# Windowed attention with an MLP: the set-up before the first softmax, and the place of the first key-projection unit

### Which function is being tuned?

```python
def _attn_ref(q, k, v, n_global, n_local):
    B, H, S, D = q.shape                       # 2, 8, 768, 64; n_global 8, n_local 96
    scores = (1.0 / np.sqrt(D)) * np.matmul(q, k.transpose(0, 1, 3, 2))
    rel = np.arange(S)[:, None] - np.arange(S)[None, :]
    is_global = np.arange(S)[None, :] < int(n_global)
    is_local = (rel >= 0) & (rel < int(n_local))
    keep = is_global | is_local
    dist = np.where(is_global & ~is_local, float(n_local), np.abs(rel).astype(np.float32))
    slopes = 2.0 ** (-8.0 * (np.arange(H, dtype=np.float32) + 1) / H)
    scores = scores + (-slopes[:, None, None] * dist[None, :, :])[None]
    scores = np.where(keep, scores, -1000000000.0)
    a = np.exp(scores - np.max(scores, axis=-1, keepdims=True))
    a = a / (np.sum(a, axis=-1, keepdims=True) + 1e-09)
    return np.matmul(a, v).astype(np.float32)

def _moe_ref(x, mu_k, mu_r, w_k, w_v, w_r):    # x: (2, 768, 512)
    x_prev = np.concatenate([np.zeros((B, 1, D), np.float32), x[:, :-1, :]], axis=1)
    xk = mu_k * x + (1.0 - mu_k) * x_prev
    xr = mu_r * x + (1.0 - mu_r) * x_prev
    k = np.maximum(xk @ w_k, 0.0)
    r = 1.0 / (1.0 + np.exp(-(xr @ w_r)))
    return (r * (k * k @ w_v)).astype(np.float32)

def _moe2_ref(x, g_ln, w_ch1, w_ch2):
    xn = (x - x.mean(-1, keepdims=True)) / np.sqrt(x.var(-1, keepdims=True) + 1e-06) * g_ln
    return x + np.maximum(xn @ w_ch1, 0.0) @ w_ch2
```

### Which lines change?

The load of n_global goes to the queue of SP, ahead of the first cell, and n_local stays alone on ScalarE's; the loads of mu_k, mu_r and g_ln move from ScalarE's queue to SP's, after cell 5. The distance masks use the low word of the counts at once; the joining of the two words moves to the flag, in step 2. One of the two maxima that build the distance moves ahead of the wait for the counts. ScalarE makes the first pair of tables of the kind "odd". TensorE turns the identity 16 times before the first scores. Unit 0 of the first key projection is cut into two halves, at the start of steps 24 and 25; ScalarE's weight conversions move a step forward (14, 17, 20 to 13, 16, 19), and GpSimd's subtractions for units 0 and 1 move into steps 16 and 19. (In `pe_half` the body of `pe_krc`'s loop is unchanged.)

```diff
-        C_DIST, C_EVEN, C_ALL = 21, 25, 30
+        C_DIST, C_EVEN, C_ALL = 18, 22, 30
...
-        MIX_AT, WEIGHTS_AFTER, WEIGHTS_AT = (12, 15, 18, 21), (8, 11, 14), (14, 17, 20)
+        WARM = 16
+        MIX_AT, WEIGHTS_AFTER, WEIGHTS_AT, LOW_AT = (12, 15, 18, 21), (8, 11, 14), (13, 16, 19), (16, 19)
...
-        TABLES = [("first", 0), ("odd", 0), ("first", 1), ("odd", 1), ("first", 2), ("odd", 2), ("first", 3), ("odd", 3),
+        TABLES = [("first", 0), ("first", 1), ("odd", 1), ("first", 2), ("odd", 2), ("first", 3), ("odd", 3),
                   ("even", 0), ("even", 1), ("even", 2), ("even", 3)]
+
+        def table_scale(h):
+            return -2.0 ** (-8.0 * (h + 1) / H) * D ** 0.5
...
+            sp.dma_start(counts_i[:, 0:2], n_global.bitcast(I32).partition_broadcast(P)).then_inc(d_counts, 16)
             for c in range(CELLS):
                 load_cell(sp, c)
+                if c == 5:
+                    for dst, src in ((muk, mu_k), (mur, mu_r), (gln, g_ln)):
+                        sp.dma_start(dst[:, :], src.rearrange("(c p) -> p c", p=P), allow_slow_non_contiguous=True).then_inc(d_const, 16)
                 if c in WEIGHTS_AFTER:
...
                     pool_spread(po, c - 1)
+                if c in LOW_AT:
+                    pool_weights(po, LOW_AT.index(c))
             pool_spread(po, CELLS - 1)
             po.wait_ge(spread, CELLS)
-            pool_weights(po, 0)
-            pool_weights(po, 1)
...
-        def pe_krc(pe, u):
+        def pe_half(pe, u, ft):
             kind, i, blk = UNITS[u]
             hi, lo = whi[u % NW], wlo[u % 2]
-            for ft in range(2):
...
+            return ins
+        def pe_krc(pe, u):
+            pe_half(pe, u, 0).then_inc(g_full, 1)
+            pe_half(pe, u, 1).then_inc(unit, 1)
...
+            for _ in range(WARM):
+                pe.transpose(bank[:, O_BANK[1], 0:P], ident[:, :], ident[:, :])
             for i in range(STEPS):
                 if i == 6:
                     chosen = load_flag(pe)
                 if i < CELLS:
                     pe_scores(pe, i)
+                if i == CELLS:
+                    pe.wait_ge(top, 4 * CELLS - 3)
+                    pe_half(pe, 0, 0).then_inc(g_full, 1)
+                elif i == CELLS + 1:
+                    pe.wait_ge(top, 4 * CELLS - 2)
+                    pe_half(pe, 0, 1).then_inc(unit, 1)
                 if 0 <= i - 2 < CELLS:
                     pe_weighted(pe, i - 2)
                 if 0 <= i - 1 < CELLS:
...
+            pe.wait_ge(top, 4 * CELLS)
+            for u in range(1, NU):
                 kind, i, blk = UNITS[u]
                 if kind == "y":
                     pe_y(pe, u)
                 elif kind == "v":
                     pe_v(pe, u)
                 else:
-                    if u == 0:
-                        pe.wait_ge(top, 4 * CELLS)
...
+        def act_table(ac):
+            ac.wait_ge(const, C_DIST)
+            for h in range(2):
+                ac.activation(table["odd"][:, h, :], dist[:, :], ACT.Copy, scale=table_scale(h)).then_inc(tab_act, 1)
+
         def scalar(ac):
-            ac.dma_start(counts_i[:, 0:2], n_global.bitcast(I32).partition_broadcast(P)).then_inc(d_counts, 16)
             ac.dma_start(counts_i[:, 2:4], n_local.bitcast(I32).partition_broadcast(P)).then_inc(d_counts, 16)
-            for dst, src in ((muk, mu_k), (mur, mu_r), (gln, g_ln)):
-                ac.dma_start(dst[:, :], src.rearrange("(c p) -> p c", p=P), allow_slow_non_contiguous=True).then_inc(d_const, 16)
+            act_table(ac)
...
+                if (kind, hp) == ("odd", 0):
+                    ve.wait_ge(tab_act, 2)
+                else:
+                    ve.wait_ge(tab, 2 * TABLES.index((kind, hp)) + 2)
...
+            ve.wait_ge(const, 9)
+            ve.tensor_tensor(m_a[:, :], rel[:, :], m_a[:, :], ALU.max).then_inc(const, 1)
             ve.wait_ge(d_counts, 32)
             ve.tensor_copy(words[:, :, :].rearrange("p n w -> p (n w)"), counts_i[:, :]).then_inc(const, 1)
-            ve.wait_ge(const, 10)
-            ve.tensor_scalar(carry[:, :].unsqueeze(2), words[:, :, 0:1], 0.0, 2.0 ** 32, ALU.is_lt, ALU.mult).then_inc(const, 1)
             ve.wait_ge(const, 11)
-            ve.scalar_tensor_tensor(carry[:, :].unsqueeze(2), words[:, :, 1:2], 2.0 ** 32, carry[:, :].unsqueeze(2), ALU.mult, ALU.add).then_inc(const, 1)
+            ve.tensor_scalar(m_b[:, :], rel[:, :], low_loc[:, :], NEG_DIST, ALU.is_ge, ALU.mult).then_inc(const, 1)
+            ve.tensor_scalar(m_c[:, 0:P], m_c[:, 0:P], low_glob[:, :], NEG_DIST, ALU.is_ge, ALU.mult).then_inc(const, 1)
             ve.wait_ge(const, 12)
-            ve.tensor_tensor(numbers[:, :].unsqueeze(2), words[:, :, 0:1], carry[:, :].unsqueeze(2), ALU.add).then_inc(const, 1)
+            ve.tensor_tensor(dist[:, G:WG], m_a[:, :], m_b[:, :], ALU.max).then_inc(const, 1)
             ve.wait_ge(const, 13)
-            ve.tensor_scalar(m_b[:, :], rel[:, :], n_loc[:, :], NEG_DIST, ALU.is_ge, ALU.mult).then_inc(const, 1)
-            ve.tensor_scalar(m_c[:, 0:P], m_c[:, 0:P], n_glob[:, :], NEG_DIST, ALU.is_ge, ALU.mult).then_inc(const, 1)
-            ve.wait_ge(const, 14)
-            ve.tensor_tensor(m_b[:, :], m_a[:, :], m_b[:, :], ALU.max).then_inc(const, 1)
+            ve.tensor_scalar(glob_d[:, :], m_c[:, 0:P], low_loc[:, :], None, ALU.max).then_inc(const, 1)
             ve.wait_ge(const, 15)
-            ve.tensor_scalar(glob_d[:, :], m_c[:, 0:P], n_loc[:, :], None, ALU.max).then_inc(const, 1)
-            ve.wait_ge(const, 16)
-            ve.tensor_tensor(dist[:, G:WG], rel[:, :], m_b[:, :], ALU.max).then_inc(const, 1)
-            ve.wait_ge(const, 17)
             ve.tensor_copy(dist[:, 0:G], glob_d[:, 0:G]).then_inc(const, 1)
-            ve.wait_ge(const, 18)
             own = dist[:, G + L:WG]
             ve.tensor_tensor(dist_first[:, 0:P - L], own[:, 0:P - L], glob_d[:, 0:P - L], ALU.min).then_inc(const, 1)
             ve.tensor_tensor(dist_first[:, P + G:WG], own[:, P - L:P], glob_d[:, P - L:P], ALU.min).then_inc(const, 1)
             dve_table(ve, 0)
-            dve_table(ve, 1)
...
+            lo, hi, up = words[:, :, 0:1], words[:, :, 1:2], carry[:, :].unsqueeze(2)
+            ve.tensor_scalar(up, lo, 0.0, 2.0 ** 32, ALU.is_lt, ALU.mult).then_inc(const, 1)
+            ve.wait_ge(const, C_EVEN + 1)
+            ve.scalar_tensor_tensor(up, hi, 2.0 ** 32, up, ALU.mult, ALU.add).then_inc(const, 1)
+            ve.wait_ge(const, C_EVEN + 2)
+            ve.tensor_tensor(numbers[:, :].unsqueeze(2), lo, up, ALU.add).then_inc(const, 1)
+            ve.wait_ge(const, C_EVEN + 3)
...
+        def dve_one_less(ve):
             ve.wait_ge(d_const, 48)
             for one, mu in ((omk, muk), (omr, mur)):
                 ve.tensor_scalar(one[:, :], mu[:, :], -1.0, 1.0, ALU.mult, ALU.add).then_inc(om_done, 1)
...
-                for n in (2 + 2 * i, 3 + 2 * i):
+                for n in (1 + 2 * i, 2 + 2 * i):
...
+                elif i == 10:
+                    dve_one_less(ve)
```

More of the change, by code:

```diff
@@ L61, in windowed_attention_mlp @@
         n_glob, n_loc = numbers[:, 0:1], numbers[:, 1:2]
+        low_glob, low_loc = words[:, 0, 0:1], words[:, 1, 0:1]
         bank = ctx.enter_context(nc.psum_tensor("bank", [P, 8, 512], F32))
@@ L116, in flat @@
             return a.rearrange("p b n -> p (b n)")
-        pool_const, const, tab, om_done = (sem(n) for n in ("pool_const", "const", "tab", "om_done"))
+        pool_const, const, tab, tab_act, om_done = (sem(n) for n in ("pool_const", "const", "tab", "tab_act", "om_done"))
         d_const, d_counts = sem("d_const"), sem("d_counts")
@@ L207, in windowed_attention_mlp @@
         GEN_MIX = GEN_START + B * NP * NT * GEN_PASS
-        GEN_END = GEN_MIX + 4 * C
+        GEN_END = GEN_MIX + 4 * C + 1
         def load_flag(eng):
@@ L275, in general_tensor @@
             passes(pe, body)
+            pe.wait_ge(chain, GEN_MIX + 4 * C)
+            pe_half(pe, 0, 0)
+            pe_half(pe, 0, 1).then_inc(chain, 1)
         def general_vector(ve):
@@ L496, in pe_bank_free @@
                     pe.wait_ge(xc, C * (blk + 1))
-        def pe_krc(pe, u):
+        def pe_half(pe, u, ft):
             kind, i, blk = UNITS[u]
             hi, lo = whi[u % NW], wlo[u % 2]
-            for ft in range(2):
[L502 to L527, removed]
-                else:
-                    ins.then_inc(unit, 1)
@@ new lines, in pe_half @@
+            use = G_USE[(kind, blk, 2 * i + ft)]
+            o = g_bank(use)
+            if ft == 0:
+                pe.wait_ge(w_hi, u + 1)
+            pe_bank_free(pe, use)
+            for c in range(C):
+                a = slice(c * 256 + ft * P, c * 256 + (ft + 1) * P)
+                n = c + C * (kind == "r")
+                if kind == "c":
+                    pe.wait_ge(z_hi_done, C * blk + c + 1)
+                    pe.matmul(o, hi[:, a], z_hi[:, c, :], start=c == 0, stop=False, skip_group_check=True)
```

(27 more changed lines are left out.)

### What does the profiler show before the change?

How to read it: one execution, slowest core, us unless ns; L and a number is a source line. 1 busy time by engine, 2 the same in 40 slices (tenths; PEclk the granted TensorE clock), 3 DMA queues, 4 the chain that set the end, 5 groups by cost and what they waited for, 6 DMA issues and landing times.

```text
span 549.6 us, 7642 instructions
## 1 busy us (share of the span) xinstructions
PE 528.4 (96%) x2760; PEld 426.5 (78%) x2760; DVE 225.1 (41%) x551; ACT 262.4 (48%) x518; POOL 205.5 (37%) x138
## 2 busy tenths in 40 slices
PE   3999887999999999999999999999999999999997
PEld 2778666888887888888888878888888888888885
DVE  5977676470786223210028961332344012421002
ACT  3788888484686444522117755445233213533110
POOL 1211111544443443444434335344343443444431
PEclk9999999999999999999999999999999999999999
DMA  5357441332322322323234322322423325223212
GB/s 173 114 189 234 144 119 48 93 101 83 109 78 78 113 78 81 111 79 113 77 115 153 117 76 78 114 78 76 116 76 80 112 78 190 79 80 112 77 39 76
DMA packets 51735, 56.85 MB, mean 103 GB/s; under 512 B 4081, under 2 KB 40945, under 8 KB 51697
## 3 DMA queue, kind: packets, MB, share of 16 engines
q1 hardware_dynamic: 48096, 53.19, 31.4%
q10 hardware_dynamic: 3600, 3.16, 1.7%
HBM read 53.19 MB, written 3.15 MB: 103 GB/s over the span
## 4 chain that ended last, share of the span: by engine, by line
PE 87%; ACT 6%; issue 3%; DVE 2%; DVEq 0%; ACTq 0%
PE bank L525 14%; PE bank L580 8%; PE bank L512 8%; PE bank L579 8%; PE bank L514 8%; PE bank L583 8%; PE bank L517 6%; PE bank L519 6%; PE bank L541 4%; PE bank L544 4%; PE bank L540 4%; ACT probs L627 3%; PE bank L479 2%; PE bank L459 2%; PE bank L444 2%
## 5 line engine op out<-in xcount | busy, mean ns | idle before, releaser
L412 POOL TENSOR_TENSOR wlo<-raw,whi 128x1024 fp32r<-128x1024 f32 x78 | 188.5, 2417 | 252.9 <-PE bank L525 143.7
L646 ACT ACTIVATE whi<-raw 128x1024 fp32r<-128x1024 f32 x78 | 82.4, 1056 | 90.3 <-PE bank L583 90.3
L844 DVE SCALAR_TENSOR_TENSOR up_lo<-bank,up_hi 128x512 fp32r<-128x512 f32 x48 | 33.2, 692 | 109.3 <-ACT up_hi L694 109.3
L512 PE MATMUL bank<-z_hi,whi 128*128 128x512 f32 x192 | 75.9, 395 | 0.0
L580 PE MATMUL bank<-whi,up_lo 128*128 128x512 f32 x192 | 75.7, 394 | 0.0
L579 PE MATMUL bank<-whi,up_hi 128*128 128x512 f32 x192 | 75.6, 394 | 0.0
L514 PE MATMUL bank<-z_lo,whi 128*128 128x512 f32 x192 | 75.6, 394 | 0.0
L583 PE MATMUL bank<-wlo,up_hi 128*128 128x512 f32 x192 | 75.5, 393 | 0.0
L694 ACT ACTIVATE up_hi<-bank 128x512 fp32r<-128x512 f32 x48 | 28.7, 597 | 75.0 <-PE bank L525 75.0
L517 PE MATMUL bank<-up_lo,whi 128*128 128x512 f32 x144 | 57.0, 396 | 0.8 <-DVE x_f L853 0.8
L519 PE MATMUL bank<-up_lo,whi 128*128 128x512 f32 x144 | 56.8, 394 | 0.0
(11 more groups left out here) (96 smaller groups left out, 737.3 us busy)
## 6 DMA issues: line engine op xcount, KB each, us to landing
raw<-in_moe_w_ch SPq DMA_DIRECT2D x48, 512.0 KB, 3.6
qk_cell<-in_qk_cells SPq DMA_DIRECT2D x24, 308.0 KB, 3.6
raw<-in_moe_w_k SPq DMA_DIRECT2D x12, 512.0 KB, 3.4
raw<-in_moe_w_v SPq DMA_DIRECT2D x12, 512.0 KB, 3.7
v_cell<-in_v_cells SPq DMA_DIRECT2D x24, 192.0 KB, 2.4
raw<-in_moe_w_r SPq DMA_DIRECT2D x6, 512.0 KB, 3.8
out<-x_tok ACTq DMA_DIRECT2D x12, 256.0 KB, 2.3
counts_i<-in_n_global ACTq DMA_DIRECT2D x1, 1.0 KB, 4.4
```

Of the source, the lines that this page charges most:

```text
L412: po.tensor_tensor(wlo[u % 2][:, :], raw[u % NW][:, :], whi[u % NW].bitcast(F32), ALU.subtract).then_inc(w_lo, 1)
L512: pe.matmul(o, hi[:, a], z_hi[:, c, :], start=c == 0, stop=False, skip_group_check=True)
L646: ac.activation(whi[u % NW], raw[u % NW][:, :], ACT.Copy).then_inc(w_hi, 1)
```

### What were the times without the change?

| what | value |
|---|---|
| time, median of 3 runs | 551.25 us (551.12 to 551.48) |
| profiled execution | 551.56 us, span 549.6 us |
| PE busy | 528.4 us (96%) |
| ACT busy | 262.4 us (48%) |
| DVE busy | 225.1 us (41%) |
| POOL busy | 205.5 us (37%) |
| chain that ended last | PE 87%, ACT 6%, issue 3%, DVE 2% |
| granted TensorE clock | 1.00 in all slices |

### Faster or slower?

The edit cost 0.83% of the run time.

The changed kernel takes 555.87 us (median of five, 554.30 to 558.13) against 551.25 us: a ratio of 1.0083, 95% interval 1.0056 to 1.011. It is slower by 0.8%. The profiled execution took 554.30 us, the quickest of the five.

What follows compares the result with a forecast made beforehand. TensorE was taken to bound the kernel from about 99.5 us on, the change acting ahead of that. Terms: -1.7 - 1.7 - 1.7 + 0.4 = -4.7 us, 546.5 us; with a possible table load 546.8 us, range 545.0 to 549.0 us.

Steps and rivals of the forecast that it cites:

- the start: Kernel start up to the first scores and transposes: shorter VectorE work, earlier counts and faster TensorE, -3.4 us in all.
- the end of the attention: TensorE's 1.73 us idle time before the last but one weighted sum: the first half unit fills it, 1.7 us gained.
- GpSimd's 2.4 us subtractions fit between two denominators: Attention steps: GpSimd's moved subtractions of 2.4 us were to hold up no denominator; no cost entered in the sum.
- The set-up itself: Before the first maximum: 1.3 us less VectorE work, counts on two queues perhaps 0.4 us sooner, 1.7 us in all.
- The turns of the identity: Sixteen early TensorE transposes until the first cell lands: full rate from the first scores, another 1.7 us gained.
- The given-back terms: Losses set against the gains: 0.4 us for conversions beside a mix's rounding, and a possible second activation-table load.
- The merged conversions: Attention steps: weight conversion shares a step with a mix's rounding, about 0.15 us lost, three times, 0.4 us.
- The second load of activation tables: Before the first exponential: could take 1.3 us back, so the forecast went from 546.5 to 546.8 us.
- The way to the other side: Slower case: two denominators each held up 2.4 us, conversions 0.6 us each, early transposes useless; about 554.5 us, chance 0.04.

### Why was the prediction wrong?

Forecast were 546.8 us, faster by 4.5 us; measured were 555.87 us against 551.25 us. In the terms of the forecast the start (-3.4 us) gave 2.2 us, the end of the attention (-1.7 us) gave 2.0 us, and GpSimd's passes beside VectorE's subtractions, put at nothing, cost 7.2 us in the profiled execution.

- **The main cause.** The change placed GpSimd's subtractions of weights (2.4 us each, two inputs in SBUF) over four places in which VectorE subtracts a mix's rounded part (two inputs in SBUF too). Whichever started second stood still until the other ended. In two attention steps a 0.69 us subtraction took 1.66 and 1.67 us; with the clock that fell behind one of them this cost 2.7 us. In the first key units a pair of 1.36 us took 3.50 us, twice, and cost 4.5 us, most of it as two TensorE waits of 1.99 and 1.93 us. With the passes moved off all four places the kernel took 546.69 us, about 9 us less than the changed kernel, and no subtraction of a mix took more than 0.694 us. The Trainium skill says it in "SBUF — State Buffer", section "SBUF: two separate sides": VectorE and GpSimd share a pair of SBUF ports under an exclusive lock, taken for a whole instruction, also by a VectorE operation with two SBUF inputs against a GpSimd operation that reads SBUF. The traces agree: the 1.66 us are the rest of GpSimd's pass, 1.11 us, plus 0.55 us.
- **The step that failed first** was that "GpSimd's 2.4 us subtractions fit between two denominators". They did fit, and no denominator was late, but I had asked only what waits for GpSimd, and not what VectorE does meanwhile. VectorE reads from PSUM during most of a step, and those operations lost nothing: in the kernel before, a copy from PSUM at 97.99 us took its usual 0.69 us beside a GpSimd pass of 2.36 us. The exceptions are a mix and its subtraction, once in three steps each, and the pass was put over the subtraction. The sign stood in the trace of the kernel before: 12 VectorE subtractions of the same shape, each beside a GpSimd pass, took 1.50 to 1.69 us instead of 0.69 us.
- **The end of the attention**, half of the first key unit put into a wait of TensorE, was taken as 1.7 us of TensorE's own time. It brought 2.0 us, but the sum stopped there. TensorE ended unit 1 1.55 us earlier, and that end releases GpSimd's next pass, while VectorE's pair of subtractions stayed at 109.4 us, where it had stood before (109.5 us). In the kernel before, the pair ended 0.22 us ahead of the pass; that margin was in the trace. With GpSimd made to wait for the pair, and nothing else changed, both TensorE waits were gone and the kernel took 550.39 us.
- **The start** was forecast at 3.4 us and gave 2.2 us. The set-up itself gave 2.6 us at the first maximum, more than the 1.7 us said, since the counts landed 1.6 us earlier and not 0.4 us; VectorE's work behind them got 1.0 us shorter, and not 1.3 us. The turns of the identity, forecast at 1.7 us, depended on the execution: in the profiled one of the changed kernel the second scores still took 1.92 us, after 1.87 us of idle time, and the granted clock read 0.77 from 5 to 10 us; in another kernel with the same start they took 1.05 us, after 1.56 us of idle time. Of four traces with this start, two show the one and two the other. Without the turns the kernel with the passes apart took 548.60 us and stood 1.3 us further back at cell 6. And some of it was taken back: where the turns worked, a lead of 4.2 us at cell 2 was 2.8 us at cell 3 and stayed so. In between, VectorE waited 0.7 us longer for TensorE's transposes, spent 1.1 us instead of 0.6 us on the flag, which now holds the three small steps, and 0.2 us more on a bias table.
- **The given-back terms.** The merged conversions (a weight conversion in one step with a mix's rounding), put at 0.4 us, cost nothing by themselves: with the two early GpSimd passes moved into steps 17 and 20, the lead was 2.13 us at cell 16 and 2.12 us at cell 23. But they make an idle time of TensorE of 1.1 us, and behind one of these the clock fell in one execution of the kernel with all passes apart, which cost 1.1 us. The second load of activation tables, for which 0.3 us were kept, didn't come: the trace has one load at the start, at 1.18 us.
- **The way to the other side** that I named, at 554.5 us, had the right engine and the wrong wait: two denominators held up by GpSimd's early passes, conversions at 0.6 us each, turns that bring nothing. The passes did cost the time, but through VectorE's subtractions and not through the denominators; the conversions cost nothing by themselves, and the loss in the key units wasn't in it. That its sum comes near the measured time is luck. Its chance, 0.04, was too small.
- **The forecast itself**, 546.8 us, is near what the change is worth without the collisions, 546.69 us, and that too is partly luck: in the trace of that kernel the start gave 2.8 us instead of 3.4 us and the end of the attention 1.9 us instead of 1.7 us, and the 0.7 us of given-back terms did not come in its executions at full clock.

Open is how much of the median above the profiled execution is due to the clock: the five executions of the changed kernel show mean granted clocks of 0.985 to 0.994, and only the quickest has a trace here.

### What carries over to other kernels?

Before work of GpSimd is moved, list what VectorE does in the same stretch, and mark every operation of it with two inputs in SBUF: in these traces a pass of GpSimd beside one of these took as long as if the two stood in a row, while operations that read an input from PSUM ran beside it unharmed. The trace of before can tell which: look for an operation that takes longer than others of its shape, and for what GpSimd does at that moment. And when a change lets one engine end earlier, look at what that end releases, and measure its distance to what the other engines do at that moment; 0.22 us of margin doesn't survive a gain of 1.5 us.

### What did the runs show of the hardware?

- A collision lengthens the second operation by nearly the whole rest of the first one, in either order. A VectorE subtraction that began 1.11 us ahead of the end of GpSimd's pass took 0.97 us longer. GpSimd's pass took 2.79 us instead of 2.42 us when VectorE's subtraction had started 0.15 us ahead of it and had 0.54 us to go, and VectorE's next subtraction then waited for that pass and took 2.84 us instead of 0.69 us.
- Two inputs in SBUF are not the only case. In the kernel before a bias table that VectorE makes from one SBUF tensor into another took 0.50 us instead of 0.27 us at 25.57 us, beside GpSimd's copy of 25.53 to 25.93 us. No run here tests this one.
- An idle time of TensorE of about 2.1 us between busy stretches had no fixed result: behind 2.10 us in step 17 of the changed kernel the scores took 1.05 us, behind 2.11 us three steps later 1.92 us, with a granted clock of 0.91 from 70 to 90 us. Once, in the kernel with the passes apart, the rate fell in step 17 behind 1.13 us of idle time, with the weighted sums at 1.71 us and the transposes at 1.97 us, the lower of the two levels. "TensorE: Matmul & The Clock Gate" of the Trainium skill, section "What's actually happening", tells of two levels, 1.2 and 2.4 GHz, and, for the rise from the one to the other, of a moment that varies from run to run. The traces agree with the two levels: 1.92 against 1.05 us for the same scores. Of the fall they show that it came in one execution and not in another.
- The granted clock read 1.00 in the first 15 us of the kernel before, although its first transposes took 1.97 us for eight, which later took 1.09 us; without the turns of the identity the kernel with the passes apart shows the same. At the start of these traces the durations tell the level and the clock row does not.
